# Stores on ScalarE's queue, double-buffered block sums and a new plan of side work in a fused attention and two-layer MLP kernel

### What does this kernel compute?

```python
B, H, S, D = 4, 8, 576, 64
scores = scale * q @ k^T ; masked ; softmax ; attn @ v      # per batch and head
x = attn_out as (2304, 512)
h = x @ w_in;  g = np.maximum(0.01 * h, h);  x1 = g @ w_out   # 512 -> 2048 -> 512
a = x1 @ w1;  b = x1 @ w2                                    # 512 -> 1024
out = (a * b @ w3) @ w_out                                   # -> 512
```

### What does the change do?

The stores of ring blocks (`store_ring`) and of sums (`store_sums`) move from SyncE's list to ScalarE's. `s_raw` and `s_op` get two buffers, and the semaphore of the stored sums is one for each. The first two pairs' sums (PRE_SUMS) are made in the opening phase. Splits of weight blocks are planned by time before use instead of six blocks ahead; attention's places, its loads and the order of the seven quarters of x are planned anew, and each quarter is a planned item of its own. T1 and T2 lie in spare space under other tensors. For the fast h stages, POOL made all low parts of g; now VectorE makes those of even f, and also those of odd f in the last two tiles of each half. Low parts of g and c come earlier in VectorE's order, high parts earlier in ScalarE's.

```diff
+PRE_SUMS = 2
+G_LOW, g_lows = {}, {"vector": 0, "pool": 0}
+for b, f in sorted(G_ORDER, key=G_ORDER.get):
+    where = "pool" if is_fast(b, "h") and f % 2 and f % CF < CF - 2 else "vector"
+    g_lows[where] += 1
+    G_LOW[b, f] = (where, g_lows[where])
...
-QUARTERS = ("B11", "T1", "T2", "B21", "T3", "B22", "T4")
+QUARTERS = ("B11", "T1", "B21", "T2", "T3", "T4", "B22")
...
-SCORES_AT = {1: [24, 31.5, 39, 73, 80, 87, 94, 104, 114, 124, 134, 144]}
+SCORES_AT = {1: [28, 36, 44, 76, 83, 90, 98, 107, 116, 125, 134, 143]}
-    SCORES_AT[b] = [2 + 12.2 * g for g in range(GROUPS)]
+    SCORES_AT[b] = [1 + 12 * g for g in range(GROUPS)]
...
-        plan("attn load", next(m for m in range(len(BLOCKS)) if START[FIRST_STEP[m]] >= t + 3), (b, g))
+        free = BASE[b - 1] + SCORES_AT[b][g - QK_RAW] if g >= QK_RAW else 0
+        load = max(t - 8, free + 16)
+        plan("attn load", next(m for m in range(RAW, len(BLOCKS)) if START[FIRST_STEP[m]] >= load), (b, g))
-        plan("v", at(t + 1.6), (b, g))
+        plan("v", at(t + 3.2), (b, g))
-        plan("values", at(t + 12.8), (b, g))
-        plan("x", at(t + 12.8) + 1, (b, g))
-for n, block in [(n, blk) for n, blk in enumerate(RAW_BLOCKS) if n >= LEAD]:
-    plan("split", FIRST_STEP[block - LEAD], block)
+        plan("values", at(t + 16), (b, g))
+        plan("x", at(t + 16) + 1, (b, g))
+SPLIT_AT = {block: at(START[FIRST_STEP[block]] - (16 if BLOCKS[block][0] == 0 else 9.6))
+            for block in RAW_BLOCKS[LEAD:]}
+for block, n in SPLIT_AT.items():
+    plan("split", n, block)
 for k, (n0, n1) in enumerate(MAKE_PAIRS):
-    where = at(max(START[FIRST_STEP[max(n1 - 4, 0)]], 5.0 * k))
+    if k < PRE_SUMS:
+        continue
+    where = at(max(START[FIRST_STEP[max(n1 - 6, 0)]], 3.2 + 6.4 * (k - PRE_SUMS)))
     plan("sums", where, k)
     plan("sums high", where + 1, k)
     plan("sums low", where + 2, k)
-    r = RAW_INDEX[n1]
-    plan("sums store", r + RAW + 2, k)
+    plan("sums store", where + 4, k)
 for n in MAKES:
-    plan("ring store", RAW_INDEX[n] + RAW + 1, n)
+    plan("ring store", SPLIT_AT[n] + 2 if n >= LEAD else n, n)
+for k in range(PRE_SUMS):
+    plan("sums store", 2 * k + 1, k)
...
+        with nc.sbuf_tensor("s_raw", [P, 2, 4, 2 * P], F32) as s_raw, \
+                nc.sbuf_tensor("s_op", [P, 2, 4, 2, 2 * P], F32R) as s_op:
...
-        sums_stored = sem("sums_stored")
+        sums_stored = [sem(f"sums_stored{i}") for i in range(2)]
...
             def high_sums(k):
                 act.wait_ge(sums_made, 4 * k + 4)
-                if k:
-                    act.wait_ge(sums_stored, 16 * 4 * k)
-                copy(s_op[:, :, 0, :], s_raw[:]).then_inc(sums_hi_made, 1)
+                if k >= 2:
+                    act.wait_ge(sums_stored[k % 2], 16 * 4 * (k // 2))
+                copy(s_op[:, k % 2, :, 0, :], s_raw[:, k % 2]).then_inc(sums_hi_made, 1)
+
+            def store_ring(n):
+                k = next(k for k, pair in enumerate(MAKE_PAIRS) if n in pair)
+                stage, i = pair_made(k)
+                act.wait_ge(w_lo_made, splits(n))
+                for product, (row, col) in PLAIN.items():
+                    if MAKE_PAIRS[k][row] == n:
+                        blk, sub = OPERAND[stage, i, product]
+                        act.dma_start(operands[stage][blk, :, sub, :],
+                                     w_op[:, n % RING, col].rearrange("p h n -> p (h n)").bitcast(F32)).then_inc(
+                                         ring_stored[n % RING], 16)
+
+            def store_sums(k):
+                stage, i = pair_made(k)
+                act.wait_ge(sums_lo_dve, k + 1)
+                act.wait_ge(sums_lo_pool, k + 1)
+                for product, q in SUMS.items():
+                    blk, sub = OPERAND[stage, i, product]
+                    act.dma_start(operands[stage][blk, :, sub, :],
+                                 s_op[:, k % 2, q].rearrange("p h n -> p (h n)").bitcast(F32)).then_inc(sums_stored[k % 2], 16)
```

More of the change, by code:

```diff
@@ L307, with plan_quarters @@
         plan("low c", after(n, 0.8), (s.b, s.i))
+def plan_quarters(b, x, part, us):
+    if part == 0:
+        for kind, name, later in (("quarter sum", "T1", 0), ("quarter high", "B11", 0), ("quarter high", "T1", 0.8),
+                                  ("quarter low", "B11", 0.8), ("quarter low", "T1", 1.6)):
+            plan(kind, at(us + later), (b, x, name))
+    else:
+        for kind, name, later in (("quarter sum", "T2", 0), ("quarter high", "B21", 0), ("quarter high", "T2", 0),
+                                  ("quarter low", "B21", 0), ("quarter low", "T2", 0), ("quarter sum", "T3", 0.8),
+                                  ("quarter high", "T3", 1.6), ("quarter low", "T3", 1.6), ("quarter sum", "T4", 1.6),
+                                  ("quarter high", "T4", 3.2), ("quarter low", "T4", 3.2), ("quarter high", "B22", 4.0),
+                                  ("quarter low", "B22", 4.0)):
+            plan(kind, at(us + later), (b, x, name))
+for n, s in enumerate(STEPS):
     if s.stage == "x11" and s.last and s.i in (1, 3) and is_fast(s.b, "ab"):
-        plan("quarters", n + 1, (s.b, "x1", s.i // 2))
+        plan_quarters(s.b, "x1", s.i // 2, START[n + 1])
 for b, x in QUARTERED:
     if x == "x":
-        plan("quarters", STEP_OF[b - 1, "y", 0, 3], (b, "x", 0))
-        plan("quarters", DUE and at(BASE[b - 1] + SCORES_AT[b][-1] + 12.8) + 2, (b, "x", 1))
+        plan_quarters(b, "x", 0, START[STEP_OF[b - 1, "y", 0, 3]])
+        plan_quarters(b, "x", 1, START[at(BASE[b - 1] + SCORES_AT[b][-1] + 16) + 2])
 PRE_STEPS = GROUPS + 2
@@ L338, in splits_by, with sums_by @@
     return max(0, LEAD * (i - PRE_STEPS + 5) // 4) if i < PRE_STEPS else LEAD
+def sums_by(i):
+    return sum(1 for k in range(PRE_SUMS) if splits_by(i) >= 2 * k + 2)
 def chunks_done(i):
@@ L376, in fused_kernel @@
         w_op = sb("w_op", [P, RING, 2, 2, 2 * P], F32R)
+        with nc.sbuf_tensor("x_spare", [P, KD, S], F32) as x_spare:
+            pass
         x_hi = sb("x_hi", [P, KD, S], F32R)
@@ L384, in fused_kernel @@
             pass
+        with nc.sbuf_tensor("x1_spare", [P, KD, S], F32) as x1_spare:
+            pass
         x1_hi = sb("x1_hi", [P, KD, S], F32R)
@@ L387, in fused_kernel @@
         x1_raw = sb("x1_raw", [P, KD, S], F32)
-        with nc.sbuf_tensor("s_raw", [P, 4, 2 * P], F32) as s_raw, nc.sbuf_tensor("s_op", [P, 4, 2, 2 * P], F32R) as s_op:
+        with nc.sbuf_tensor("s_raw", [P, 2, 4, 2 * P], F32) as s_raw, \
+                nc.sbuf_tensor("s_op", [P, 2, 4, 2, 2 * P], F32R) as s_op:
             pass
@@ L391, in fused_kernel @@
         t_lo = sb("t_lo", [P, 4, 2, HALF], F32R)
-        with nc.sbuf_tensor("t_raw", [P, 2, 2, HALF], F32) as t_raw:
-            pass
         partial = sb("partial", [P, 2, 3, HALF], F32)
@@ L436, in fused_kernel @@
         h_scaled, g_made, g_hi_made, g_lo_made = sem("h_scaled"), sem("g_made"), sem("g_hi_made"), sem("g_lo_made")
+        g_lo_pool_made = sem("g_lo_pool_made")
         x1_begun, x1_summed = sem("x1_begun"), sem("x1_summed")
@@ L490, in weight_block, with wait_g_lo @@
             return w_c[2 * i + q]
+        def wait_g_lo(eng, b, f):
+            where, count = G_LOW[b, f]
+            eng.wait_ge(g_lo_made if where == "vector" else g_lo_pool_made, count)
         def wait_entry_free(eng, who):
@@ L499, in wait_entry_free @@
             if stage == "h" and len(before) == 3:
-                eng.wait_ge(g_lo_made, G_ORDER[b, i])
+                wait_g_lo(eng, b, i)
             elif stage == "h":
-                eng.wait_ge(g_lo_made, G_ORDER[b, 2 * i + (before[3] == "B")])
+                wait_g_lo(eng, b, 2 * i + (before[3] == "B"))
             elif stage == "ab" and before[3] == "B":
@@ L580, in load_first @@
                         load_raw(x, weight_block(RAW_BLOCKS[x - PRE_BLOCKS]))
[L582 to L601, removed]
             def load_block(n):
@@ L618, in load_block @@
                     load_raw(r, weight_block(n))
[L619 to L622, removed]
                 else:
                     if b == 1:
-                        sp.wait_ge(sums_stored, 16 * 4 * len(MAKE_PAIRS))
+                        for e in range(2):
+                            sp.wait_ge(sums_stored[e], 16 * 2 * len(MAKE_PAIRS))
                         for e in range(RING):
@@ L697, in low_sums @@
                 pool.wait_ge(sums_hi_made, k + 1)
-                pool.tensor_tensor(s_op[:, 2:4, 1, :], s_raw[:, 2:4, :], s_op[:, 2:4, 0, :].bitcast(F32),
+                pool.tensor_tensor(s_op[:, k % 2, 2:4, 1, :], s_raw[:, k % 2, 2:4, :], s_op[:, k % 2, 2:4, 0, :].bitcast(F32),
                                    ALU.subtract).then_inc(sums_lo_pool, 1)
@@ L721, in low_g @@
                 pool.tensor_tensor(g_lo[:, f % CF, :], tmp[:, entry, :], g_hi[:, f % CF, :].bitcast(F32),
-                                   ALU.subtract).then_inc(g_lo_made, 1)
```

(84 more changed lines are left out.)

### What did one profiled run look like?

One profiled execution on the slowest core, in us unless ns is written; L12 is line 12 of the kernel. 1 busy time (PEld: TensorE's weight loads), 2 busy tenths in 40 slices (PEclk: granted clock), 3 DMA queues, 4 the chain that ended last, 5 costly groups with the idle time before them and its releaser, 6 DMA issues.

```text
span 1128.6 us, 16775 instructions
## 1 busy us (share of the span) xinstructions
PE 901.2 (80%) x6080; PEld 848.5 (75%) x6080; DVE 483.8 (43%) x796; ACT 465.3 (41%) x1137; POOL 432.1 (38%) x352
## 2 busy tenths in 40 slices
PE   6997368458655369889878989889689998897898
PEld 3656368458555369879878989789688998897898
DVE  2674254246433335252625563614445545042450
ACT  3762244335323235354624454635434545151342
POOL 4553255237322323292641251744711415243021
PEclk9998679679877688889978999889799999898999
DMA  9643564344435253745825747738258647262771
GB/s 239 164 136 115 184 206 140 125 145 140 141 104 188 97 184 130 241 143 175 240 76 183 282 156 227 212 113 258 64 169 265 205 166 231 96 222 95 239 264 42
DMA packets 83409, 191.94 MB, mean 170 GB/s; under 512 B 9600, under 2 KB 19840, under 8 KB 83328
## 3 DMA queue, kind: packets, MB, share of 16 engines
q1 hardware_dynamic: 81024, 186.16, 51.9%
q10 hardware_dynamic: 2304, 4.72, 1.1%
HBM read 154.66 MB, written 36.18 MB: 169 GB/s over the span
## 4 chain that ended last, share of the span: by engine, by line
PE 49%; POOL 14%; DMA 13%; SPq 8%; DVE 7%; ACT 5%; issue 4%; ACTq 0%; DVEq 0%; POOLq 0%
PE unit_ps L1341 26%; PE unit_ps L1372 11%; POOL w_op L692 6%; DMA qk_raw<-attn_qk 5%; POOL g_lo L721 5%; PE unit_ps L1306 4%; SPq L600 3%; PE o_ps L1293 3%; DMA operands_ab<-s_op 3%; DMA operands_h<-s_op 2%; PE p_ps L1372 2%; SPq L590 2%; DMA w_raw<-w_c 1%; POOL k_lo L715 1%; SPq L553 1%
## 5 line engine op out<-in xcount | busy, mean ns | idle before, releaser
L1341 PE MATMUL unit_ps<-g_hi,w_op 128*128 128x288 f32 x1536 | 293.2, 308 | 40.2 <-POOL g_lo L721 36.4
L1341 PEld LDWEIGHTS unit_ps<-g_hi,w_op 128*128 128x128 f32 x1536 | 240.1, 198 | 43.3 <-issue 33.3
L692 POOL TENSOR_TENSOR w_op<-w_raw,w_op 128x512 fp32r<-128x512 f32 x128 | 180.3, 1416 | 239.4 <-ACT w_op L1060 226.9
L1372 PE MATMUL unit_ps<-t_hi,w_op 128*128 128x288 f32 x768 | 182.3, 307 | 27.3 <-ACT partial L1060 25.6
L1341 PE MATMUL unit_ps<-g_lo,w_op 128*128 128x288 f32 x768 | 170.7, 305 | 0.0
L1341 PE MATMUL unit_ps<-x_hi,w_op 128*128 128x288 f32 x512 | 110.9, 338 | 64.5 <-DVE tmp L865 56.2
L1372 PEld LDWEIGHTS unit_ps<-t_hi,w_op 128*128 128x128 f32 x768 | 134.2, 194 | 35.3 <-issue 21.6
L1341 PEld LDWEIGHTS unit_ps<-x_hi,w_op 128*128 128x128 f32 x512 | 92.7, 228 | 66.4 <-issue 58.0
L715 POOL TENSOR_TENSOR k_lo<-qk_raw,qk_hi 128x448 fp32r<-128x448 f32 x48 | 60.7, 1264 | 196.0 <-ACT qk_hi L1060 195.9
L1341 PEld LDWEIGHTS unit_ps<-g_lo,w_op 128*128 128x128 f32 x768 | 129.8, 198 | 0.0
L1372 PE MATMUL unit_ps<-t_lo,w_op 128*128 128x288 f32 x384 | 115.1, 300 | 0.0
(11 more groups left out here) (88 smaller groups left out, 1602.9 us busy)
## 6 DMA issues: line engine op xcount, KB each, us to landing
w_op<-operands_h SPq DMA_DIRECT2D x84, 512.0 KB, 3.8
w_op<-operands_ab SPq DMA_DIRECT2D x84, 512.0 KB, 4.3
qk_raw<-attn_qk SPq DMA_DIRECT2D x96, 208.0 KB, 4.8
w_raw<-w_out SPq DMA_DIRECT2D x64, 256.0 KB, 5.3
w_raw<-w SPq DMA_DIRECT2D x32, 256.0 KB, 4.2
operands_h<-s_op SPq DMA_DIRECT2D x32, 256.0 KB, 4.1
operands_ab<-s_op SPq DMA_DIRECT2D x32, 256.0 KB, 4.0
w_raw<-w_c SPq DMA_DIRECT2D x32, 256.0 KB, 5.1
```

The lines of the kernel that those rows point to most:

```text
L692: pool.tensor_tensor(w_op[:, n % RING, :, 1, :], halves(raw), w_op[:, n % RING, :, 0, :].bitcast(F32), ALU.subtract).then_inc(w_lo_made, 1)
L1341: last = pe.matmul(unit(s.user)[:, half, 0:HALF], w[:, term, cols], m[:, tile, half * HALF:(half + 1) * HALF], start=s.first and k == 0 an ...
L1372: last = pe.matmul(bank[:, 0:HALF], w[:, term, cols], m[:, k], start=p in ("P1", "P2", "P5") and k == 0 and n == 0, stop=k == 1 and n == 2 ...
```

### How long did it take before?

| | before |
|---|---|
| time, median of 3 runs | 1128.73 us (1128.48 to 1135.89) |
| the profiled execution's own time | 1130.37 us |
| its span | 1128.6 us |
| TensorE (PE) busy | 901.2 us, 80% |
| VectorE (DVE) busy | 483.8 us, 43% |
| ScalarE (ACT) busy | 465.3 us, 41% |
| GpSimd (POOL) busy | 432.1 us, 38% |
| granted TensorE clock, mean | 0.893 |
| HBM read, written | 154.66 MB, 36.18 MB |

### Faster or slower?

Faster: a run takes 18.1% less time than it did.

| | before | after |
|---|---|---|
| time, median | 1131.7 us (1128.48 to 1135.89, 4 runs) | 926.58 us (923.91 to 929.23, 4 runs) |
| ratio, 95% interval | 1 | 0.8186 [0.8143, 0.8228] |
| span of the profiled execution | 1128.6 us | 922.1 us |
| granted TensorE clock, mean | 0.893 | 0.983 |

A forecast was written before the change was run, and what follows sets the result against it. The prediction took one buffer of block sums, whose stores ScalarE awaits, to bound the first batch, and summed 1128.7 - 90 - 15 + 5 to about 1029 us; it predicted 1030 us, range 985 to 1085 us.

The forecast's parts named there:

- What bounds the first batch: First batch, 100 to 400 us: one buffer of block sums makes ScalarE wait 120.6 us for stores, passed on to TensorE.
- the price of batches 1 to 3: After the first batch: sharing g's low parts returns about 15 us; replanned quarters and attention enter the sum as +5.
- the first batch counted over 300 of its 364 us: First batch, 100 to 400 us: two buffers bring this stretch to about 210 us, so -90 us.
- ScalarE taken for its next limit: First batch with two buffers: ScalarE's 104.6 us busy plus some 57 us of store issues gives 162 us.
- Sharing the low parts of g: Later than the first batch: sharing with VectorE returns about 15 us of TensorE's 36.4 us waiting for POOL.
- The clock: First batch: granted clock 0.78 from 100 to 400 us; at the late pace its 1166 matmuls need 164 us.
- the new places of the quarters and of attention: Quarters and attention planned anew: worth a few us at most, either way.
- The way to be slower (1145 us): ScalarE's in-order waits for low parts before stores, and a costlier issue, stall evacuation as long as landings: about 1145 us.

### Why the direction was right and the size was half of what came

The kernel took 926.58 us; forecast were 1030 us and at least 985. The forecast gain was 100 us, the measured one 205. What bounds the first batch was right. Three steps of the sum failed: the price of batches 1 to 3 (-10 us forecast, -82.0 measured), the first batch counted over 300 of its 364 us, and ScalarE taken for its next limit.

**The main cause: the ring of pair sums in the first batch.** The forecast said that the wait of ScalarE for stored sums bounds the first batch, and that TensorE's idle time is that wait passed on. That was right. With two buffers for the sums and nothing else changed, the kernel before went from 1128.5 to 1007.4 us, its first batch from 364.4 to 243.2 us, and TensorE's idle time there from 135.1 to 33.7 us. All changes together bring that stretch to 239.9 us.

**The second buffer and the rest of the plan overlap.** Four measured first batches tell it:

| first batch, us | all else as before | all else as in the kernel after |
|---|---|---|
| one buffer | 364.4 | 277.9 |
| two buffers | 243.2 | 239.9 |

Before, the stores of pair k stood behind a load that waits for the sums of k+1, and the high parts of k+1 waited for the stores. A second buffer breaks this ring. The new plan takes the stores from behind that load, and it also moves splits, sums and attention. The two gains (121.2 and 86.5 us) come to 124.5 us together and not to 208. That the 86.5 us are the place of the stores fits the ring but is not shown, as no run moved the stores alone. With two buffers it doesn't matter which queue issues them: with all 112 on SyncE again the kernel took 924.5 us, after 926.6.

**The stretch was cut too short.** The forecast took 90 us from the 300 us between 100 and 400 us. The same ring went on to 460 us: ScalarE waited another 26.3 us for stored sums behind 400 us. The forecast's own pace, 210 of 300 us, over the whole 364.4 us gives 255 us, so -109 us; 19 us were lost in the cut.

**ScalarE was not the next limit.** The forecast added 57 us of store issues to ScalarE's busy time and kept 46 us above the time that TensorE needs for two full engines not interleaving. An issue of a sum's store on ScalarE's queue took 0.47 to 0.53 us (medians), near the 0.6 us assumed, so the sum was fair, but the conclusion wasn't: putting the issues back on SyncE changed the first batch from 239.9 to 241.4 us. ScalarE had the slack; in the stretch TensorE is busy 206.4 of 239.9 us, so its own work is most of the time. The estimate missed 15 us there (255 against 240).

**Batches 1 to 3 were priced at -10 us and gave -82.0.** This is the largest error, 72 of about 105 us. Three terms failed:
- Sharing the low parts of g was put at 15 us, under half of the 36.4 us of waits. With POOL making them all again, the kernel took 959.8 us, and batches 1 to 3 grew from 586.2 to 622.1 us. So it is worth 35.9 us (33.3 us by the medians): 23.8 us of idle time, where the waits for g's low parts go from 29.4 to 10.0 us, and 12.1 us of busy time, at a granted clock of 0.99 in place of 0.96. VectorE had room in that stretch (313.0 us busy of 586.2, with the work added).
- The clock was left out. The forecast used it for the first batch only. In batches 1 to 3 the same matmuls (4178 and 4179 in the traces) took 586.6 us at a granted clock of 0.93 and 555.5 us at 0.99. The Trainium skill, TensorE: Matmul & The Clock Gate, section What's actually happening, says that the throttled state is the default and activity releases it. The runs agree in kind: first batches with 135.1, 53.8 and 33.5 us of idle time (before, one buffer in the kernel after, after) had granted clocks of 0.80, 0.89 and 0.96.
- The rest of the plan was put at next to nothing: the new places of the quarters and of attention at "a few us at most, either way", the splits and the order within a step not at all. Without the sharing of g it came to 82.0 - 35.9 = 46.1 us. Splits put back to six blocks ahead cost 9.7 us in batches 1 to 3 (kernel 940.0 us, clear of 926.6); the old order within a step cost 4.4 us, which its interval doesn't tell from nothing. This leaves 82.0 - 35.9 - 9.7 - 4.4 = 32.0 us to the new places of attention and of the quarters, or to parts acting together. That share was not isolated and stays open. The traces show what it looks like: from the kernel before to the one after with POOL making g's low parts, TensorE's idle time there fell from 81.7 to 54.5 us and its busy time from 586.6 to 567.6 us. Its waits for ScalarE's copies (`partial`, `tmp`) fell from 25.6 + 8.9 to 15.1 us, and those for g's low parts from 36.4 + 3.4 to 29.4 us.

**The way to be slower (1145 us) did not come about.** The forecast named one: ScalarE, waiting in order for low parts before each store, stalls as long as it had for the landings. ScalarE's costliest group of idle time in the first batch after is 14.2 us, and the profile shows nothing that it waited for there; the one for stored sums alone had been 146.9 us.

### What carries over to other kernels?

- Where an engine waits for a buffer to be stored, follow the ring once round: what stands ahead of the store in its queue, and does that wait for the next item? Here the landing was 3.9 of 16 us. A second buffer alone gave 121 us of the first batch, the new plan with one buffer 86 us, and both together 124.5 us, so such gains are not to be added.
- Price a bound over its whole stage, not over a round window, and price the clock with the idle time: here 153 us of idle time took 54 us of busy time with it.
- Where a busier engine waits for one engine's items, look at the waits and not at that engine's mean load (POOL was busy 249.1 of 668.2 us). With 30 of 48 low parts of g moved to an engine with room, the waits for them fell from 29.4 to 10.0 us, and the forecast of 15 us was less than half of what the move gave.

### What did the runs show of the hardware that was not expected?

The low part of g costs different times on the two engines, and on VectorE its time depends on what POOL does. POOL's took 1385 ns at least (median 1427) in the kernel before. VectorE's in the kernel after, and POOL's work beside it (timeline: start us, us):

```profile
180.45 1.78 DVE L906 TENSOR_TENSOR g_lo<-tmp,g_hi 128x576 fp32r<-128x576 f32 x1
182.82 1.48 DVE L906 TENSOR_TENSOR g_lo<-tmp,g_hi 128x576 fp32r<-128x576 f32 x1
185.51 0.75 DVE L906 TENSOR_TENSOR g_lo<-tmp,g_hi 128x576 fp32r<-128x576 f32 x1
```

```profile
180.33 1.28 POOL L715 TENSOR_TENSOR w_op<-w_raw,w_op 128x512 fp32r<-128x512 f32 x1 [3.27 <-ACT w_op L1078]
182.39 1.30 POOL L715 TENSOR_TENSOR w_op<-w_raw,w_op 128x512 fp32r<-128x512 f32 x1 [0.77 <-ACT w_op L1078]
186.18 1.15 POOL L738 TENSOR_TENSOR k_lo<-qk_raw,qk_hi 128x448 fp32r<-128x448 f32 x1 [2.50 <-ACT qk_hi L1078]
```

The first two started while a POOL subtraction ran and ended 0.62 and 0.61 us after it (182.23 against 181.61, 184.30 against 183.69); the third began with POOL idle and took 0.75 us. They stand for the rest: in the timeline of the kernel after, 24 of VectorE's low parts of g start while a POOL operation runs, and all of them end 0.60 to 0.63 us after it; the five with POOL idle throughout take 0.74 to 0.75 us. The Trainium skill, SBUF — State Buffer, section SBUF: two separate sides, says that a VectorE operation with two SBUF inputs and a GpSimd operation that reads SBUF share a pair of ports as an exclusive lock: the one that starts first has it for its whole length, and the other is blocked. These rows agree, with 1.48 and 1.78 us beside 0.75. Moving low parts to VectorE therefore bought a shorter operation as well as a second worker, and some of it is spent waiting for POOL: VectorE's busy time in batches 1 to 3 rose by 313.0 - 281.9 = 31.1 us for 30 operations, 1.04 us each.
